# Scores of a mixed block's second head: one copy per tile, or a step of its own

**Profiler page.** How to read it: one execution, slowest core, us unless ns; L and a number is a source line. 1 busy time by engine, 2 the same in 40 slices (tenths; PEclk the granted TensorE clock), 3 DMA queues, 4 the chain that set the end, 5 groups by cost and what they waited for, 6 DMA issues and landing times.

```text
span 760.8 us, 13886 instructions
## 1 busy us (share of the span) xinstructions
PE 667.3 (88%) x4660; PEld 566.5 (74%) x4660; DVE 520.3 (68%) x1105; ACT 465.5 (61%) x878; POOL 391.2 (51%) x433
## 2 busy tenths in 40 slices
PE   2376869999989999999999898359999999999993
PEld 2355657877868788888887677258989989999992
DVE  5899987889769899898988043644555554555520
ACT  5787867787877778777877446514554544535511
POOL 3497699688777776876777643300202202202112
PEclk9965979999999999999999999659999999999998
DMA  9579349877747585867668899271638448267222
GB/s 324 236 246 371 126 156 407 319 269 285 293 136 273 218 314 231 334 248 288 248 254 320 334 347 389 92 266 33 185 121 276 128 161 287 90 202 209 88 30 34
DMA packets 41905, 174.40 MB, mean 229 GB/s; under 512 B 11056, under 2 KB 12080, under 8 KB 35760
## 3 DMA queue, kind: packets, MB, share of 16 engines
q1 hardware_dynamic: 37472, 163.81, 58.2%
q0 software_dynamic: 4384, 9.98, 5.9%
HBM read 147.26 MB, written 45.73 MB: 254 GB/s over the span
## 4 chain that ended last, share of the span: by engine, by line
PE 70%; POOL 10%; ACT 6%; DMA 5%; issue 4%; DVE 4%; another core or an unknown queue 0%; SPq 0%; POOLq 0%; ACTq 0%; DVEq 0%
PE bank L1120 12%; PE bank L969 10%; PE ps_scores L1106 9%; PE bank L932 7%; PE bank L909 6%; PE bank L1106 6%; PE bank L1125 4%; PE ps_scores L862 4%; PE bank L937 3%; PE bank L893 3%; POOL expo L1558 2%; DMA q_raw<-q_rows_dram 2%; PE bank L949 2%; POOL w_in_parts L1570 2%; PE bank L1088 2%
## 5 line engine op out<-in xcount | busy, mean ns | idle before, releaser
L1695 POOL DMA_INDIRECT out_dram<-ye,xe x24 | 42.8, 1784 | 217.4 <-ACT ye L1466 212.6
L401 DVE MAX8 top<-rest 128x8 f32<-128x576 f32 x216 | 152.3, 747 | 0.0
L1558 POOL TENSOR_TENSOR expo<-scores,expo 128x576 f32<-128x576 f32 x72 | 102.8, 1429 | 64.0 <-ACT scores L1188 63.9
L411 DVE MATCH_REPLACE8 rest<-top,rest 128x576 f32<-128x576 f32 x144 | 105.8, 743 | 0.0
L969 PE MATMUL bank<-w_out_high,g_parts 128*128 128x512 f32 x288 | 99.6, 407 | 0.0
L1120 PE MATMUL bank<-w_hi,he_t 128*128 128x512 f32 x256 | 91.9, 400 | 0.0
L589 DVE TENSOR_TENSOR w_lo<-raw,w_hi 128x1024 fp32r<-128x1024 f32 x64 | 77.9, 1225 | 19.4 <-ACT w_hi L1408 18.5
L932 PE MATMUL bank<-w_in_parts,x_t 128*128 128x512 f32 x272 | 73.3, 414 | 7.8 <-POOL w_in_parts L1570 5.0
L909 PEld LDWEIGHTS bank<-v,prob_t 128*64 128x64 f32 (+1 forms) x1440 | 58.6, 148 | 28.5 <-ACT prob_t L1215 11.7
L909 PE MATMUL bank<-v,prob_t 128*64 128x65 f32 (+1 forms) x1440 | 74.5, 244 | 3.9 <-ACT prob_t L1215 3.8
L401 DVE MAX8 top<-scores 128x8 f32<-128x576 f32 x72 | 52.7, 747 | 34.2 <-ACT scores L1156 33.8
(11 more groups left out here) (192 smaller groups left out, 1582.0 us busy)
## 6 DMA issues: line engine op xcount, KB each, us to landing
w_in_parts<-w_parts_dram SPq DMA_DIRECT2D x32, 2048.0 KB, 8.5
raw<-w_dram SPq DMA_DIRECT2D x64, 512.0 KB, 9.4
x_sorted_dram<-x_sorted_dram SPq DMA_DIRECT2D x7, 2570.0 KB, 14.9
w_parts_dram<-w_in_parts SPq DMA_DIRECT2D x4, 2048.0 KB, 8.8
q_raw<-q_rows_dram SPq DMA_DIRECT2D x18, 256.0 KB, 6.8
xe<-x_sorted_dram SPq DMA_DIRECT2D x8, 514.0 KB, 4.7
w_in_raw<-w_in_dram SPq DMA_DIRECT2D x4, 1024.0 KB, 7.8
w_out_raw<-w_out_dram SPq DMA_DIRECT2D x4, 1024.0 KB, 15.9
```

The source lines that it names most:

```text
L401: nc.vector.max(dst, src).then_inc(chain if r < ROUNDS - 1 else dve_top, 1)
L411: nc.vector.match_replace(rest[:, k, :], top[:, (n + k) % 4, 8 * r:8 * r + 8], src, LOWEST).then_inc(chain, 1)
L1558: nc.gpsimd.tensor_tensor(expo[:, n % 4, :], scores[:, n % SBUFS, :], expo[:, n % 4, :], ALU.mult).then_inc(pool_prob, 1)
```

**Starting point.**

| what | us |
|---|---|
| time, median of 3 runs | 762.52 |
| lowest and highest of the runs | 758.35, 763.77 |
| the profiled execution: its own time | 762.52 |
| the profiled execution: its span | 760.8 |
| TensorE busy, matmuls | 667.3 (88% of the span) |
| TensorE busy, weight loads (overlap the matmuls) | 566.5 (74%) |
| VectorE busy | 520.3 (68%) |
| ScalarE busy | 465.5 (61%) |
| GpSimd busy | 391.2 (51%) |

**Task.**

```python
def _attn_ref(q, k, v):
    scores = scale * np.matmul(q, k.transpose(0, 1, 3, 2))
    kth = np.partition(scores, -top_k, axis=-1)[..., -top_k:-top_k + 1]
    scores = np.where(scores >= kth, scores, -1000000000.0)
    ...
    return np.matmul(attn, v)          # softmax in between

def reference(...):
    x = attn_out.transpose(0, 2, 1, 3).reshape(B * S, H * D)
    x = _moe_ref(x, w_in, w_out, alpha)      # 512 -> 2048 -> 512, PReLU
    return _moe2_ref(x, ...)                 # gates, top 2 of 8 experts
```

**Modification.** In the mixed block the scores of the two heads become two steps. The tile's first step makes the even head's scores on all 128 rows and signals `pe_scores`; ScalarE copies rows 0 to 63 of them. The second step, `other_scores`, waits for that copy (`act_scores`), makes the odd head's scores in the same PSUM tile and signals `pe_other`; ScalarE copies rows 64 to 127 at the end of its round and signals `act_other`. In TensorE's list the second step stands after the first layer's matmuls of the round (or after the value matmuls, in even rounds) and before the second layer's. The next tile's scores wait for `act_other`; so does VectorE's top-32 search. The loads of the next keys and queries now wait for `pe_other`.

```diff
@@ -100,6 +100,8 @@
 
 W_IN_HIGH_AT = {0: (0,), 1: (1,), 2: (2,), 3: (3,), 11: (4, 5), 13: (6, 7)}
 W_IN_LOW_AT = {2: 0, 3: 1, 4: 2, 5: 3, 12: 4, 13: 5, 14: 6, 15: 7}
+
+OTHER_AT = {MIXED * HEADS - AHEAD + i: i for i in range(HEADS)}
 
 
 def wait(eng, sem, count):
@@ -228,6 +230,8 @@
         act_k_high = sem("act_k_high")
         act_k = sem("act_k")
         k_low = sem("k_low")
+        pe_other = sem("pe_other")
+        act_other = sem("act_other")
         w_in_in = [sem(f"w_in_in{c}") for c in range(CHUNKS)]
         w_in_stored = [sem(f"w_in_stored{c}") for c in range(CHUNKS)]
         w_in_back = [sem(f"w_in_back{i}") for i in range(2)]
@@ -380,7 +384,7 @@
                 nc.vector.tensor_tensor(w_out_low[:, at], w_out_raw[:, at], w_out_high[:, at].bitcast(F32),
                                         ALU.subtract).then_inc(dve_w_low, 1)
 
-            def topk_pair(tile, n, pairs, x_of=None):
+            def topk_pair(tile, n, pairs, mixed=False, x_of=None):
 
 
                 pair = n // 2
@@ -394,6 +398,8 @@
                             dve.wait_ge(chain, LINKS * pair + 4 * r - 1 + k)
                         elif k:
                             dve.wait_ge(act_scores, tile + 2)
+                        if r == 0 and mixed:
+                            dve.wait_ge(act_other, n + k + 1)
                         if r == 0 and k:
                             plain(dve)
                         src = rest[:, k, :] if r else scores[:, n + k, :]
@@ -419,7 +425,7 @@
 
             def one_block(blk, first=False, mixed=False, after_mixed=False):
                 for pair in range(PAIRS):
-                    topk_pair(HEADS * blk + 2 * pair, 2 * pair, PAIRS * blk + pair,
+                    topk_pair(HEADS * blk + 2 * pair, 2 * pair, PAIRS * blk + pair, mixed,
                               blk - 1 if pair == 2 and not first else None)
                     if isinstance(blk, int) and PAIRS * blk + pair in W_LOW_AFTER:
                         low_w_out(W_LOW_AFTER[PAIRS * blk + pair])
@@ -675,7 +681,7 @@
 
             def second_keys(i):
                 if i:
-                    sp.wait_ge(pe_scores, HEADS * MIXED + i)
+                    sp.wait_ge(pe_other, i)
                 at = k_slot(1, 2 * i)
                 sp.dma_start(k_raw[:, at:at + 2, :],
                              kt_in[HEADS + 2 * i:HEADS + 2 * i + 2].rearrange("h p n -> p h n")).then_inc(k_in_second[i], 16)
@@ -700,6 +706,8 @@
             def next_queries(blk, parts=(0, 1)):
                 for part in parts:
                     sp.wait_ge(pe_scores, 8 * blk - 4 + 4 * part)
+                    if isinstance(blk, int) and blk == MIXED + 1:
+                        sp.wait_ge(pe_other, 4 + 4 * part)
                     load_q(blk, part)
 
             def load_w_in(c):
@@ -856,10 +864,10 @@
 
         @block.tensor
         def _(pe):
-            def score_parts(n_q, b, h, to=P):
+            def score_parts(n_q, b, h):
                 for n in range(2):
                     for a, part in enumerate((q_high, q_low)):
-                        mm = pe.matmul(ps_scores[0:to, n, 0:HALF], part[:, n_q, 0:to],
+                        mm = pe.matmul(ps_scores[:, n, 0:HALF], part[:, n_q, :],
                                        k_parts[:, k_slot(b, h), n * HALF:(n + 1) * HALF],
                                        start=(a == 0), stop=(a == 1))
                 return mm
@@ -872,16 +880,24 @@
 
                 if h % 4 == 0:
                     pe.wait_ge(q_ready[h // 4], blk + 1)
+                head = h
+                if isinstance(blk, int) and blk == MIXED:
+                    b, head = h // PAIRS, 2 * (h % PAIRS)
+                    keys_ready(b, head)
                 if isinstance(blk, int) and blk == 0:
                     keys_ready(0, h)
+
                 wait(pe, act_scores, tile)
-                if isinstance(blk, int) and blk == MIXED:
-                    b, head = h // PAIRS, 2 * (h % PAIRS)
-                    keys_ready(b, head + 1)
-                    score_parts(h, b, head + 1)
-                    score_parts(h, b, head, DIM).then_inc(pe_scores, 1)
-                else:
-                    score_parts(h, b, h).then_inc(pe_scores, 1)
+                if isinstance(tile, int) and tile - 1 - AHEAD in OTHER_AT:
+                    pe.wait_ge(act_other, OTHER_AT[tile - 1 - AHEAD] + 1)
+                score_parts(h, b, head).then_inc(pe_scores, 1)
+
+            def other_scores(i):
+
+                b, head = i // PAIRS, 2 * (i % PAIRS) + 1
+                keys_ready(b, head)
+                pe.wait_ge(act_scores, MIXED * HEADS + i + 1)
+                score_parts(i, b, head).then_inc(pe_other, 1)
 
             def prob_transpose(tile, h, blk):
                 pe.wait_ge(pool_prob, tile + 1)
@@ -1005,6 +1021,8 @@
                         prob_values(tile, h, blk, mixed_block, b)
                     if mlp and h in FIRST_AT:
                         first_layer(blk - 1, FIRST_AT[h])
+                    if isinstance(tile, int) and tile in OTHER_AT:
+                        other_scores(OTHER_AT[tile])
                     if mlp and h in SECOND_AT:
                         second_layer(blk - 1, SECOND_AT[h])
                     if rest and h in REST_SECOND_AT:
@@ -1153,8 +1171,14 @@
                 act.wait_ge(pe_scores, tile + 1)
 
                 wait(act, pool_prob, tile - SBUFS + 1)
-                nc.scalar.activation(scores[:, n % SBUFS, :].rearrange("p (a b) -> p a b", a=2),
-                                     ps_scores[:, :, 0:HALF], ACT.Copy, scale=DIM ** -0.5).then_inc(act_scores, 1)
+                rows = slice(0, DIM if isinstance(tile, int) and tile // HEADS == MIXED else P)
+                nc.scalar.activation(scores[rows, n % SBUFS, :].rearrange("p (a b) -> p a b", a=2),
+                                     ps_scores[rows, :, 0:HALF], ACT.Copy, scale=DIM ** -0.5).then_inc(act_scores, 1)
+
+            def copy_other(h):
+                act.wait_ge(pe_other, h + 1)
+                nc.scalar.activation(scores[DIM:, h % SBUFS, :].rearrange("p (a b) -> p a b", a=2),
+                                     ps_scores[DIM:, :, 0:HALF], ACT.Copy, scale=DIM ** -0.5).then_inc(act_other, 1)
 
             def high_queries(blk, part):
                 act.wait_ge(q_in[part], 16 * blk + 16)
@@ -1353,6 +1377,8 @@
                         high_w_in(piece)
                     if isinstance(tile, int) and tile in W_HIGH_AT:
                         high_w_out(W_HIGH_AT[tile])
+                    if isinstance(tile, int) and tile in OTHER_AT:
+                        copy_other(OTHER_AT[tile])
                     if isinstance(tile, int) and tile in K_HIGH_BEHIND:
                         second_high_keys(K_HIGH_BEHIND[tile])
                     if h % 4 == 3:
```

**After the run.** Run time went up by 0.65%.

The kernel takes 767.11 us (median of 7 runs, 764.79 to 769.11) against 762.52 us before: the ratio is 1.0065, with a 95% interval of 1.0037 to 1.0094. That is slower by 0.65%, some 5 us.

What follows compares the result with a forecast made beforehand. TensorE was taken to bound the stretch of the eight rounds, busy 23.98 of 25 us at full clock. The sum was 762.5 + 5.0 + 3.0 - 1.5 = 769 us, with 762 to 778 us holding it 8 times in 10.

Steps and rivals of the forecast that it cites:

- the likeliest class: Whole kernel: a time within 1% of the old one, chance 0.52, against 0.44 for slower and 0.04 for faster.
- No work saved, a copy added: Mixed tiles: TensorE keeps eight score matmuls each; ScalarE gains one 0.64 us copy a tile, 5.1 us in all.
- The waits, forecast at 8.0 us: Eight mixed-block rounds: TensorE's second-half matmuls wait for ScalarE's first copy, 5.0 us in three rounds, 3 in five.
- The other five rounds: Remaining mixed-block rounds, where ScalarE has less to do: estimated waits of 0.6 us each, 3 us together.
- Minus 1.5 us for old waits: Same rounds, holding about 1 us of TensorE idle time: 1.5 us off for waits that replace old ones.
- VectorE's later scores are hidden: Mixed-block rounds: VectorE gets its scores some 3 us later, hidden by the five rounds of lead.
- What is lost in the loop isn't made up: From 315 to 350 us TensorE is busy 34.95 of 35 us, so early waits are not made up.
- The best other way: Mixed-block rounds: ScalarE drifts with TensorE, new waits only replace old ones, time stays 762 us; no separate chance given.

**Why the prediction was right, and where its sum was off.**

Forecast were 769 us and a range of 762 to 778, most likely within 1% or slower. Measured were 767.11 us, a ratio of 1.0065, which is in the range and in the likeliest class. The forecast added one thing to the old time: 8.0 us of waits of TensorE, in eight rounds, for ScalarE's copy of the first head's scores, less 1.5 us of old waits that they replace. That mechanism is the one that the traces show. That the sum comes so near is partly luck: the waits, net of the old ones, came out 1.7 us smaller than it had them, and 2.4 us that it had no term for (1.7 of half clock, 0.7 unexplained) came on top.

**Main cause.** TensorE waits, in front of the new second score step, until ScalarE has copied the first half out of the one score tile that both share. In the nine rounds around the mixed block TensorE's idle time rose from 2.96 to 7.72 us and the stretch grew from 56.9 to 64.1 us, 64.4 us in a second trace. With ScalarE's first copy alone moved ahead of its other work in those rounds, these waits were gone and the stretch took 60.5 us, in both of two traces. The same move in the kernel before, as a control, gained nothing (57.6 us for 56.9). So the waits carry 3.6 of 7.1 us. With the second step alone moved behind the second layer's matmuls, which removes the waits of the even rounds, the kernel took 762.2 us where the changed kernel took 766.5 in the same set of runs (ratios 1.0017 and 1.0069 to the kernel before, intervals apart). In the time the move of the copy shows less: 764.3 and 765.4 us in two sets of runs (ratios 1.0042 and 1.0062, for 1.0065 and 1.0069 of the changed kernel), with intervals that overlap, so that move is shown by traces and not by times. With both moves together the kernel took 767.8 us again: there TensorE waited for the second copy instead, 3.1 us from start to start. The cause is the hand-over of the one score tile, and removing its first wait alone doesn't remove its price.

**No work saved, a copy added: right, and the copy is free.** The forecast gave ScalarE 5.1 us more work and no price of its own. With ScalarE's copy split in the kernel before, and nothing else changed, ScalarE was 5.4 us busier and the time was 761.7 us, a ratio of 1.0000.

**The waits, forecast at 8.0 us: right in kind, too large; 5.9 us measured.** In three rounds 0.3, 2.1 and 2.6 us were forecast from the distance between ScalarE's copy and TensorE's matmuls in the trace before; measured were 0.93, 2.07 and 0.99 us. The sum, 5.0, became 4.0: each wait delays the next round, and ScalarE catches up meanwhile (it stood idle for 3.4 us ahead of the third), so a lateness of 2.6 us read from the old trace doesn't stand once 2.1 us were waited in the round before. The other five rounds, put at 3.0 us, had 1.9 us (two waits of 0.72 and one of 0.20 for the first copy, and one of 0.28 for the second copy, a wait that the forecast didn't name).

**Minus 1.5 us for old waits: nearly right, 1.1 us measured.** The other waits of these rounds were 2.40 us before (0.72 for probabilities, 0.29 for the score copy, 1.39 for a dense-layer copy) and 1.27 us after (0.20 and 1.07, both for dense-layer copies).

**Left out: the clock.** Net idle time was thus 4.8 us, where 6.5 were forecast. That the loop still lost 7.1 us is because half clock took 3.4 us of it instead of 1.7. In five of the six traces of kernels with a second step it took 3.4 us and in the sixth 1.7 us; in the three traces without one 1.7, 1.7 and 0 us. That the added waits cause the longer half clock is argued from this; it did not go away when the waits in front of the second step did, so its trigger stays open. The last 0.7 us are in neither account. A wait can cost more than the idle time that the profile gives it: where the next tile's scores waited for the second copy, they started 0.56 us behind the last transpose instead of 0.03, and 0.28 us of that were counted as idle. The changed kernel has one such wait, which makes some 0.25 of the 0.7 us. The Trainium skill (Perfetto Trace Analysis, "Identifying the Most-Contended Engine") says that matmul busy time is no good measure of how close TensorE is to its roofline (the best it can reach), because matmuls are pipelined. The numbers here agree in a small way: the same matmuls fill 52.3 us before and 53.0 after, with the half clock taken off.

**VectorE's later scores are hidden: right.** VectorE waited up to 5.7 us for them, and in the changed kernel TensorE never waited for the probabilities in those rounds. With the second step put last and ScalarE's copy first, VectorE waited 8.0 us and TensorE 0.42 us for probabilities. That kernel took 767.8 us, but its loss lay in TensorE's waits for the second copy and in half clock, not in late probabilities.

**What is lost in the loop isn't made up: right, with one caution.** Round after round up to the loop's end the changed kernel stayed 6.95 to 6.98 us behind. The one pair of traces gives 4.7 us back in the routing part, which a second trace of the same kernel didn't repeat (326.2 and 331.0 us from the loop's end to the end of the span). So the medians differ by 4.6 and 5.4 us in two sets of runs where the loop lost 7; the gap of some 2 us is no more than the traces scatter by (326.2 to 332.7 us over nine traces for that last part).

The best other way, that the new waits only replace waits that come anyway, did not happen: TensorE had only 3.0 us of idle time in nine rounds to replace.

**What to carry to other kernels.**

When one producer fills a shared buffer in two steps with a consumer's copy between, the price is not the copy but the producer's wait at the hand-over, and it is set by where that copy stands in the consumer's in-order list. Read it from the old trace as the consumer's end time less the producer's, but round by round with the earlier waits taken off, not as a sum of independent terms. Where the producer is the bound engine, keep the steps together and signal once, as the kernel before does; compare position by position along the loop and not end against end, since the part behind the loop differed by 4.8 us between two executions of one kernel, as much as the whole effect. Compare start to start as well: where a short matmul stands in front of a wait, the idle time in the profile showed only about half of the delay (0.28 of 0.52 us).

**What the runs showed of the hardware.**

ScalarE's copy of 64 partitions by 576 took 0.64 to 0.65 us, as long as the copy of 128 partitions (0.64 us). The clock fell to half inside a wait of TensorE or soon behind it, and stayed there for 3.4 us or for 6.8 us. It did so with waits of 0.72, 1.12, 1.39, 2.01 and 2.06 us (3.4 us of it each; 1.5 us behind the wait of 2.01, some 0.4 us behind the others) and of 1.86, 1.87 and 2.07 us (6.8 us of it, from inside the wait). None came with waits of 1.26 and 1.93 us in another kernel. So waits that look alike in the profile did not bring the same clock: the same wait in two traces of the changed kernel (2.07 and 2.06 us) brought 6.8 and 3.4 us of it, and the second trace had its other 3.4 us later, behind the 0.72.

The same code at about 174 us, behind a wait of some 1.0 us and one of 0.6 us, fell to half clock in four of nine traces, which were then 1.5 us later there; a pair of traces differs by that much by chance.

A score copy that TensorE waited for behind a transpose of 0.27 us delayed the next matmul by 0.52 us (start at 0.55 for 0.03 us), while the profile counted 0.28 us of idle time.
